# Attention scores turned to keys-on-partitions, with the row maxima found ten steps ahead

**Profiler page.** The page is one execution under the profiler, slowest core; times in us unless marked ns, Lnnn a source line. Parts: engine busy times, 40 slices in busy tenths (PEclk is TensorE's granted clock), DMA queues, the critical chain, the costliest instruction groups (busy, mean ns, idle before and its releaser), DMA issues.

```text
span 1046.2 us, 16547 instructions
## 1 busy us (share of the span) xinstructions
PE 957.9 (92%) x5500; PEld 829.5 (79%) x5501; DVE 456.4 (44%) x955; ACT 386.0 (37%) x678; POOL 327.2 (31%) x216
## 2 busy tenths in 40 slices
PE   6999989999999899999999997199999999999980
PEld 6898988989889788888788786188888888888860
DVE  4886878768878522322332223352222222222234
ACT  3554645546545433444344434122222222222210
POOL 1112021020221022122241134761052266764745
PEclk9998989989989999999999998599999999999995
DMA  4334243243446999930010015491192569987748
GB/s 119 94 79 119 66 121 84 78 118 89 104 110 172 297 291 291 291 87 1 17 64 1 1 41 171 162 320 49 41 310 91 201 231 365 306 294 245 263 127 275
DMA packets 144929, 161.76 MB, mean 155 GB/s; under 512 B 30720, under 2 KB 101888, under 8 KB 144896
## 3 DMA queue, kind: packets, MB, share of 16 engines
q1 hardware_dynamic: 118464, 96.30, 31.1%
q0 software_dynamic: 18368, 50.34, 15.5%
q10 hardware_dynamic: 8064, 14.68, 4.0%
HBM read 103.11 MB, written 51.90 MB: 148 GB/s over the span
## 4 chain that ended last, share of the span: by engine, by line
PE 77%; DMA 7%; DVE 6%; POOL 3%; issue 3%; SPq 2%; ACT 1%; POOLq 0%; DVEq 0%; ACTq 0%
PE ps_scores L1341 13%; PE ps_o L1365 13%; PE ps_o L1162 9%; DMA qk_raw<-in_k_dram 6%; PE ps_scores L1142 5%; PE ps_scores L1234 4%; PE ps_scores L1236 4%; PE ps_scores L1235 4%; PE ps_scores L1350 2%; PE ps_a L1150 2%; PE ps_prep L1101 2%; PE ps_b L1150 2%; PE ps_a L1221 2%; PE ps_a L1223 2%; PE ps_a L1222 2%
## 5 line engine op out<-in xcount | busy, mean ns | idle before, releaser
L489 POOL TENSOR_TENSOR w_lo<-w_raw,w_hi 128x2048 fp32r<-128x2048 f32 (+2 forms) x47 | 183.2, 3905 | 362.7 <-DMA w_raw<-in_moe_w_out_dram 274.2
L1162 PEld LDWEIGHTS ps_o<-v_in,probs_T 128*128 128x128 f32 x1152 | 142.5, 199 | 16.9 <-DVE probs_T L834 11.7
L1162 PE MATMUL ps_o<-v_in,probs_T 128*128 128x64 f32 x1152 | 148.4, 281 | 3.6 <-DVE probs_T L834 2.4
L510 POOL TENSOR_TENSOR h_gate<-h_quad,h_over 128x512 f32<-128x512 f32 x48 | 61.8, 1287 | 218.9 <-ACT h_quad L677 218.9
L1028 DVE TENSOR_SCALAR h_relu<-ps_scores 128x512 f32<-128x512 f32 x27 | 18.7, 691 | 235.0 <-PE ps_scores L1341 235.0
L824 DVE TENSOR_REDUCE row_max<-ps_scores 128x1 f32<-128x768 f32 x96 | 91.4, 952 | 15.1 <-PE ps_scores L1142 13.6
L637 ACT ACTIVATE probs<-ps_scores,row_bias,row_scale 128x768 f32<-128x768 f32 x96 | 95.6, 996 | 6.4 <-DVE row_bias L829 5.8
L900 DVE TENSOR_TENSOR gT_lo<-h_gate,gT_hi 128x512 fp32r<-128x512 f32 x48 | 33.2, 692 | 129.7 <-ACT gT_hi L680 129.7
L1365 PE MATMUL ps_o<-w_hi,h_T_hi 128*128 x216 | 87.2, 403 | 0.0
L1341 PE MATMUL ps_scores<-w_hi,x_T_hi 128*128 x216 | 85.0, 393 | 1.5 <-DVE x_T_lo L1023 1.5
L642 ACT COPY probs_T<-ps_b 128x384 f32<-128x384 f32 x96 | 46.0, 480 | 105.5 <-PE ps_b L1150 105.2
(11 more groups left out here) (203 smaller groups left out, 1824.0 us busy)
## 6 DMA issues: line engine op xcount, KB each, us to landing
w_raw<-in_moe_w_dram SPq DMA_DIRECT2D x32, 1024.0 KB, 6.7
w_hi<-in_moe_w_dram POOLq DMA_DIRECT2D x28, 1024.0 KB, 7.8
rows_dram<-zero_row SPq DMA_DIRECT2D x1, 26624.0 KB, 97.5
done_dram<-zero_row SPq DMA_DIRECT2D x1, 7936.0 KB, 125.0
x_rows<-rows_dram ACTq DMA_DIRECT2D x29, 256.0 KB, 4.0
done_dram<-y_rows ACTq DMA_DIRECT2D x27, 256.0 KB, 2.9
w_hi<-in_moe_w_in_dram POOLq DMA_DIRECT2D x8, 512.0 KB, 4.5
w_hi<-in_moe_w_out_dram POOLq DMA_DIRECT2D x8, 512.0 KB, 5.3
```

Source lines behind the costliest of these rows:

```text
L489: return pool.tensor_tensor(w_lo[:, slot, bass.ds(at, n)], w_raw[:, slot, bass.ds(at, n)], w_hi[:, slot, bass.ds(at, n)].bitcast(F32), ALU ...
L510: pool.tensor_tensor(gate[:], quad[:], over[:], ALU.add).then_inc(s_gate_made, 1)
L1162: ins = pe.matmul(ps_o[:, t * D:(t + 1) * D], PT[:, j, :], V[:, u, j, :], start=(j == 0), stop=(j == QT - 1))
```

**Starting point.**

| | us |
|---|---|
| median of 3 runs | 1050.04 (1044.74 to 1054.78) |
| profiled execution, own time | 1047.89 |
| its span in the trace | 1046.2 |
| TensorE matmuls busy | 957.9 (92%) |
| VectorE / ScalarE / GpSimd busy | 456.4 / 386.0 / 327.2 |
| first matmul of the feed-forward layer | 357.6 |

**Task.**

```python
q_bits = einsum('bhsd,dk->bhsk', q, proj) > 0        # 6 bits; k_bits likewise
mask = q_bucket[:, :, :, None] == k_bucket[:, :, None, :]
scores = where(mask, q @ k^T / sqrt(64), -1e9)
attn = exp(scores - max(scores))                     # a row without a match: all ones
attn = attn / (sum(attn) + 1e-9)
x = (attn @ v) as [1536, 512]
h = x @ w_in                                         # 2048 wide
x = gate(h) @ w_out     # h if h >= 1; 0 if h <= -1; else (h + 1)^2 / 4
noisy = x @ w_gate + log1p(exp(x @ w_noise)) * noise
out = sum over the top 2 experts of  weight * (relu(x @ w1[e]) @ w2[e])
```

**Patch.** A step now makes the scores transposed, 128 keys on partitions against 768 queries. The exponential of that goes straight into the product with the values, whose output is transposed too: 64 output columns and the row sums on partitions, 768 queries along the free axis, summed over the six steps of a head. As a maximum over keys is needed before the exponential, a first product of the high parts alone, queries on partitions, gives the row maxima ten steps ahead; they are turned on VectorE and moved by one transfer per head into a row of the operands, so that the shift is part of the contraction. The operand has four slots. The mask is made of bits that are compared in transposed form, and q is scaled by 2^-33 so that a mismatch outweighs it. Output rows are normalized on GpSimd, with the reciprocals spread by a trip through DRAM, and written to XT, the transposed X that the feed-forward layer reads. The first chunk of it is split during the attention. Seven of the eight pieces of w_out are loaded after the attention, and the last head is normalized during the feed-forward layer. All steps are unrolled. Cut to its core; lines of the removed functions are left out:

```diff
+    SHIFT = KS
+    KT = SHIFT + 1
+    STEPS = HEADS * QT
+    EXP_SCALE = float(D) ** -0.5 / SHRINK
+    UNMATCHED = -0.5
+    NO_SUM = 5e8
+    GUARD = 1e-9
+    LATE = 1
+    LEAD = 10
...
+        def due(g, ahead, *early):
+            for h, its in enumerate(early, 1):
+                if g - QT * h == -its:
+                    return h
+            h, odd = divmod(g + ahead, QT)
+            return h if odd == 0 and 0 <= h < HEADS and not 1 <= h <= len(early) else None
+        def s_bank(s):
+            return ps_st if s < QT and s % 2 else ps_s[:, 0:S]
+        def o_rows(n):
+            return slice(0, D) if n % 2 == 0 else slice(D, 2 * D)
+        def sum_row(n):
+            return D if n % 2 == 0 else 0
...
+            def copy_q_hi(h):
+                sp.wait_ge(s_hi_made, 2 * h + 1)
+                if h >= 2:
+                    sp.wait_ge(s_st_done, QT * (h - 1))
+                sp.dma_start(Bo[0:D, h % 2, 0:QT, :].bitcast(F32), A[0:D, h % 4, 0:QT, :].bitcast(F32)).then_inc(dup[h % 2], 16)
+            def load_shift(h):
+                sp.wait_ge(s_shift_turned, h + 1)
+                sp.dma_start(A[SHIFT:SHIFT + 1, h % 4, 0:QT, :].bitcast(F32), msT[0:QT, :]).then_inc(s_shift_in, 16)
+            def sums_to_columns(n):
+                sp.wait_ge(s_of_made, n + 1)
+                sp.dma_start(rsum[:, :], Of[sum_row(n):sum_row(n) + 1, 0:S]).then_inc(s_rs_in, 16)
+            def store_rr(n):
+                sp.wait_ge(s_rr_made, n + 1)
+                wait(sp, s_rr_in, 16 * n)
+                sp.dma_start(rr_dram.rearrange("(p r) -> p r", r=QT), rrec[:, :]).then_inc(s_rr_out, 16)
+            def spread_rr(n):
+                sp.wait_ge(s_rr_out, 16 * (n + 1))
+                wait(sp, s_xt_made, n)
+                sp.dma_start(Rr[o_rows(n), :], rr_dram[None, :].broadcast_to([D, S])).then_inc(s_rr_in, 16)
...
+            def normalize(n):
+                rows, b, kc, low = o_rows(n), n // H, n % H // 2, 0
+                pool.wait_ge(s_of_made, n + 1)
+                wait(pool, s_xt_made, n)
+                pool.tensor_scalar(meanv[rows], Of[rows, S:S + 1], 1.0 / (S + GUARD), None, ALU.mult).then_inc(s_mean_made, 1)
+                pool.wait_ge(s_rr_in, 16 * (n + 1))
+                pool.wait_ge(s_mean_made, n + 1)
+                pool.tensor_tensor(x0[rows, :], Of[rows, 0:S], Rr[rows, :], ALU.mult).then_inc(s_x0_made, 1)
+                pool.tensor_scalar(Rr[rows, :], Rr[rows, :], NO_SUM, meanv[rows, 0:1], ALU.is_gt, ALU.mult).then_inc(s_um_made, 1)
+                pool.wait_ge(s_x0_made, n + 1)
+                pool.wait_ge(s_um_made, n + 1)
+                at = b * S
+                while at < (b + 1) * S:
+                    ch, to = divmod(at, BANK)
+                    w = min(BANK - to, (b + 1) * S - at)
+                    last = pool.tensor_tensor(XT[rows, ch, kc, to:to + w], x0[rows, low:low + w], Rr[rows, low:low + w], ALU.add)
+                    at, low = at + w, low + w
+                last.then_inc(s_xt_made, 1)
+            for n in range(HEADS - 1):
+                if n < HALF0 + LATE:
+                    wait(pool, s_xt_made, n)
+                    first_weights(n)
+                    pool.wait_ge(s_win_split, min(n + 1, HALF0))
+                    wait(pool, s_wout_split, n + 1 - HALF0)
+                normalize(n)
+            pool.wait_ge(s_xt_made, HEADS - 1)
+            pool.wait_ge(s_pv_done, STEPS)
+            for i in range(LATE, HALF0):
+                out_weights_hi(i)
             def glue(m):
@@ -517,8 +638,15 @@
                 for c in range(2):
                     pool.indirect_dma_start(out=rows_dram, out_offset=bass.IndirectOffsetOnAxis(ap=pos[:, c, t:t + 1], axis=0),
                                             in_=X2[:, t, :], in_offset=None).then_inc(s_scattered, 16)
-            glue(0)
-            with pool.Fori(1, NF + F_XT) as m:
+            for m in range(HALF0):
+                glue(m)
+                if 1 <= m <= HALF0 - LATE:
+                    out_weights_lo(m + LATE - 1)
+            pool.wait_ge(s_gate_made, HALF0)
+            pool.wait_ge(s_wout_split, HALF0)
+            normalize(HEADS - 1)
+            pool.wait_ge(s_xt_made, HEADS)
+            with pool.Fori(HALF0, NF + F_XT) as m:
                 glue(m)
             for ch in range(1, NCH):
                 for f in range(F_XT, NF):
...
+            def raw_copy(h):
+                act.wait_ge(s_raw_ready, h + 1)
+                if h >= 3:
+                    act.wait_ge(s_lo_made, 2 * (h - 2))
+                    act.wait_ge(s_bits_ready, 2 * (h - 2))
+                act.copy(TB[:, h % 3, :, :].rearrange("p j t -> p (j t)"), ps_ab[:, 0:S]).then_inc(s_tb_copied, 1)
+            def hi_copy(h, x):
+                act.wait_ge(s_tb_copied, h + 1)
+                if h >= 4:
+                    act.wait_ge(s_st_done, QT * (h - 3))
+                to = A[0:D, h % 4, x * QT:(x + 1) * QT, :].rearrange("p j t -> p (j t)")
+                src = TB[x * D:(x + 1) * D, h % 3, :, :].rearrange("p j t -> p (j t)")
+                act.activation(to, src, ACT.Copy, scale=(SHRINK, 1.0)[x]).then_inc(s_hi_made, 1)
+            def k_hi_again(h):
+                if h >= 2:
+                    act.wait_ge(s_st_done, QT * (h - 1))
+                act.copy(Bo[D:2 * D, h % 2, QT:, :].rearrange("p j t -> p (j t)"),
+                         TB[D:2 * D, h % 3, :, :].rearrange("p j t -> p (j t)")).then_inc(s_khi_again, 1)
+            def exp(g):
+                act.wait_ge(s_st_done, g + 1)
+                if g >= 3:
+                    act.wait_ge(s_pv_done, g - 2)
+                if g == 0:
+                    act.wait_ge(s_operands_set, 1)
+                act.activation(Pf[:, g % 3, 0:S], ps_st, ACT.Exp, scale=EXP_SCALE).then_inc(s_exp_done, 1)
+            def evict(n):
+                act.wait_ge(s_pv_done, QT * (n + 1))
+                if n > 0:
+                    act.wait_ge(s_x0_made, n)
+                    act.wait_ge(s_mean_made, n)
+                    act.wait_ge(s_rs_in, 16 * n)
+                act.activation(Of[:, :], ps_po[:, 0:S + 2], ACT.Identity, bias=obias[:, n % 2:n % 2 + 1]).then_inc(s_of_made, 1)
+            act.dma_start(R[:, :, 0:D], q_d[0]).then_inc(s_raw_in, 16)
+            for g in range(FIRST_STEP, STEPS + 1):
+                if 0 <= g + 1 < STEPS:
+                    exp(g + 1)
+                if (n := due(g, -QT)) is not None:
+                    evict(n)
+                if (h := due(g, 19, 19, 16)) is not None:
+                    raw_copy(h)
+                if (h := due(g, 17, 17, 15)) is not None:
+                    hi_copy(h, 0)
+                if (h := due(g, 16, 16, 14)) is not None:
+                    hi_copy(h, 1)
+                if (h := due(g, 8, 4)) is not None:
+                    k_hi_again(h)
+                if CHUNK0 <= g < CHUNK0 + KC:
+                    x_hi(0, g - CHUNK0)
             act.wait_ge(s_const_made, 2)
...
+            def masks(h, x):
+                dve.wait_ge(s_bits_ready, 2 * h + 2)
+                if h == 0:
+                    dve.wait_ge(s_columns_made, 1)
+                if h >= 4:
+                    dve.wait_ge(s_st_done, QT * (h - 3))
+                to = A[D:KS, h % 4, x * QT:(x + 1) * QT, :].rearrange("p j t -> p (j t)")
+                at = (D, 0)[x]
+                ones_from = (c_q, c_k)[x]
+                dve.tensor_scalar(to, ps_ab[at:at + 2 * NBITS, 0:S], 0.0, ones_from[at:at + 2 * NBITS, 0:1],
+                                  ALU.is_gt, ALU.subtract).then_inc(s_masks_made, 1)
+            def q_lo(h):
+                dve.wait_ge(s_hi_made, 2 * h + 1)
+                if h >= 2:
+                    dve.wait_ge(s_st_done, QT * (h - 1))
+                dve.scalar_tensor_tensor(out=Bo[D:2 * D, h % 2, 0:QT, :].rearrange("p j t -> p (j t)"),
+                                         in0=TB[0:D, h % 3, :, :].rearrange("p j t -> p (j t)"), scalar=SHRINK,
+                                         in1=A[0:D, h % 4, 0:QT, :].rearrange("p j t -> p (j t)").bitcast(F32),
+                                         op0=ALU.mult, op1=ALU.subtract).then_inc(s_lo_made, 1)
+            def k_lo(h):
+                dve.wait_ge(s_khi_again, h + 1)
+                dve.tensor_tensor(Bo[0:D, h % 2, QT:, :].rearrange("p j t -> p (j t)"),
+                                  TB[D:2 * D, h % 3, :, :].rearrange("p j t -> p (j t)"),
+                                  Bo[D:2 * D, h % 2, QT:, :].rearrange("p j t -> p (j t)").bitcast(F32),
+                                  ALU.subtract).then_inc(s_lo_made, 1)
+            def row_max(s):
+                h, t = divmod(s, QT)
+                dve.wait_ge(s_s_done, s + 1)
+                dve.reduce_max(mx[:, h % 2, t:t + 1], s_bank(s), AX_X).then_inc(s_max_made, 1)
+            def row_shift(h):
+                dve.wait_ge(s_max_made, QT * (h + 1))
```

(125 more changed lines are left out.)

443 lines of the change are left out of this document (135 added, 308 removed).

**Effect.** Faster: a run takes 3.0% less time than it did.

The changed kernel takes 1014.3 us (median of 4 runs, 1013.25 to 1017.31) against 1050.9 us, 0.970 of the time before, with a 95% interval of 0.9648 to 0.9752. Its span in the trace is 1013.4 us.

What follows compares the result with a forecast made beforehand. TensorE was taken to bound the attention; steps of 2.8 instead of 3.50 us, less a later start, end it at 296 instead of 351 us. With hand-over costs repaid, net about 55 us less: 995 us, range 973 to 1022.

Steps and rivals of the forecast that it cites:

- TensorE sets the step: Attention: TensorE bounds it, busy 56.6 of 60 us before the change, which acts almost only there.
- The price of the new step: Attention step on TensorE: scores 0.65, maxima 0.32, values 1.29, preparation 0.33; 2.6 us at full clock, 2.8 with small waits.
- What was removed: Each attention step: six probability transpositions (0.66 us) and twelve weight-bound value instructions (1.45 us); per head, the mask transpositions.
- The 2.97 us taken for a full-clock step: Old attention: one step at full clock, read from 202.25 to 205.22 us, against 3.50 us on average.
- The end of the attention: First exponential delayed to about 30 us; 95 x 2.8 = 266 us bring the last to 296 instead of 351.
- the old step's low clock: Old attention: TensorE at a granted clock of 0.94, with a step of 3.50 us on average.
- The hand-over: Feed-forward start: immediate; late output weights and last normalization on GpSimd cost a few microseconds, repaid by dropped transpositions of X.
- The warned way to slower: Attention: scores, exponential, second ScalarE copy in series; 3.7 us a step, kernel 1080 us; slower by over 1%: chance 0.04.

Runs made afterwards that it cites:

- the two orders of issue changed: Changed kernel, SyncE issuing seven raw w_out pieces ahead of last head's reciprocals, GpSimd two high pieces before first gate, five after first two gates: 1005.73 us.
- the high pieces' issues alone changed: Changed kernel, GpSimd issuing two high pieces ahead of first gate, five behind it and the next; raw pieces stay behind last head's reciprocals: 1013.02 us.

**Why the prediction was right, and where it was not.**

**The outcome.** Forecast were 995 us (973 to 1022) and faster; measured are 1014.3 us against 1050.9, 36.6 us less where 55 were forecast. The main cause is the shorter step of the attention, 2.75 instead of 3.50 us for each of 96, which brings the last exponential from 351.3 to 295.7 us. It has two parts: 0.41 us is less work for TensorE, and 0.34 us is that the old step also held waits for k and matmuls at the half clock. With six transpositions per step put back on TensorE, the last exponential came at 349.7 us and the kernel took 1065.6 us. By the traces, 26 of the 58 us by which the feed-forward layer starts earlier were lost behind the attention.

**TensorE sets the step: right.** It was said that TensorE bounds the attention before and after. The changed kernel keeps it busy 59.9 of 60 us (120 to 180 us). Cutting 512 columns per step from the product for the maxima made the kernel 1000.3 us and the last exponential 16.0 us earlier. The limit behind it is near: with those columns gone, 36 steps in the middle took 2.73 us as before, because the copy of a head's sums waited for GpSimd.

**The price of the new step: right, and a little low.** The sum was 2.6 us at full clock: 0.65 for the transposed scores, 0.32 for the maxima, 1.29 for the f32 value product and 0.33 of preparation. While preparation and maxima both run, a step takes 2.72 us. The rows below are from the changed kernel:

```profile
203.40 0.51 PE L1198 MATMUL ps_scores<-op_a 76*128 76x512 f32 x2
...
203.75 1.46 PE L1226 MATMUL ps_po<-probs,v_sums 128*128 128x512 f32 x4
...
208.46 1.46 PE L1226 MATMUL ps_po<-probs,v_sums 128*128 128x512 f32 x4
...
209.75 0.82 PE L1172 MATMUL ps_ab<-ident,qk_raw 128*128 128x128 f32 x6
```

The maxima take 0.35 us (203.40 to 203.75), the value product 1.29 (208.46 to 209.75). A step without preparation is 2.35 us, which leaves 0.71 for the transposed scores, and 2.72 - 2.35 = 0.37 is preparation. The Trainium skill, in "FP8 and Floating Point Precision", section "TensorE Precision Notes", says that a true fp32 product takes four passes through the array. The trace agrees: four passes of 770 columns at 0.215 us per 512 are 1.29 us.

**What was removed: one of two items saved nothing.** The twelve old value instructions were listed as 1.45 us, which is their duration with its tail. By the distance between starts they took 1.28 us in the kernel before, and the new value product takes 1.29:

```profile
202.25 1.45 PE L1162 MATMUL ps_o<-v_in,probs_T 128*128 128x64 f32 x12
203.53 0.50 PE L1092 MATMUL ps_prep<-ident,qk_raw 128*128 128x128 f32 x3
203.86 0.49 PE L1150 MATMUL ps_a<-ident,probs 128*128 128x128 f32 x3
204.19 0.49 PE L1150 MATMUL ps_b<-ident,probs 128*128 128x128 f32 x3
204.44 0.59 PE L1142 MATMUL ps_scores<-op_a 76*128 76x512 f32 x2
```

What TensorE no longer does are the six transpositions, 0.58 us here (203.86 to 204.44) and 0.61 by the kernel with them put back. The 2.97 us taken for a full-clock step held 0.33 us of preparation, so without it the old step is 2.64 us and the new one 2.35. With all preparation the old step at full clock is 3.19 us (exponentials at 60.34 and 79.46 us, six steps) and the new one 2.72, so preparation became 0.18 us cheaper as well. That adds up: 0.58 for the transpositions, 0.18 of preparation and 0.07 of the scores (0.78 before, 204.44 to 205.22), less 0.35 for the maxima, are the 0.47 us by which a full step fell.

**The end of the attention: right by two misses that cancel.** First exponential at about 30, last at 296 us were forecast; 34.2 and 295.7 came. The start was 4 us too late, and 95 steps of 2.75 instead of 2.8 us gave 4.5 us back. Nor is the average what it was said to be, a full step with small waits and a clock a little under full: the first 18 steps take 3.32 us each, with stretches at the half clock, and the last 11, for which the maxima and the preparation are already done, 2.18. The late start lies partly in SyncE's queue: the first head's shift was turned by 24.0 us, but its transfer was issued at 30.48, behind q and k of a later head; no run isolates this.

**Two parts of the saving were not told apart.** The prediction priced removed work and took the old step's low clock as given. The kernel before, with q and k only issued ahead of the weight transfers, ended its exponentials at 319.2 us, 32.1 us earlier, at full clock, with 3.16 us per step, and took 1026.6 us. So of the 0.75 us saved per step 0.34 were k arriving late and the half clock that followed, which need nothing of the new scheme; 0.41 us, 39 us in all, are TensorE's work, and 15 us of that go into the longer start. In the kernel's time the reordered old kernel stands 24.7 us below the old one, and the new scheme 12.3 us below that.

**The hand-over: the step that failed.** The prediction let the late output weights and the last head's normalization cost "a few microseconds" and had the dropped transpositions of X repay them. The feed-forward layer took 303.0 instead of 285.5 us, 17.5 us more, although 32 of the 48 dropped transpositions had stood inside it, some 3.5 us at 0.11 us each (an estimate). So the cost was some 21 us and not a few. GpSimd makes its gates, and the gates waited behind seven transfer issues of 5.1 us, behind a raw piece that SyncE issued only at 323 us, after the last head's reciprocals, and behind 7.9 us of normalization. TensorE waited 6.5, 3.5 and 4.5 us at these three gates, and then ran at the half clock; of the first wait, 3.0 us remain when the issues are spread, and 2.3 us were there before the change. With the two orders of issue changed and the work the same, the layer took 295.6 us and the kernel 1005.7; with the high pieces' issues alone changed, 299.8 and 1013.0; with the normalization split over three gates as well, 288.9 and 1003.5 us. By the medians only both orders together gain clearly (8.6 us); the 1.3 us of the high pieces alone and the last 2.2 us lie within the spread of the runs and are seen in the traces only.

**The experts: not foreseen.** They took 8.6 us more, 7.2 of it one wait of TensorE for VectorE. VectorE works through a chain of small routing operations there, while GpSimd splits weights beside it, and some of the operations last until such a split ends. In the changed kernel three did, for 2.84, 5.52 and 4.37 us; in the kernel before two, for 1.14 and 4.18 us:

```profile
647.45 2.84 DVE L1127 TENSOR_SCALAR r_done_row<-r_sums 128x8 f32<-128x8 f32 x1
650.33 5.52 DVE L1128 TENSOR_TENSOR r_match<-iota_e,expert_of 128x192 f32<-128x192 f32 x1
...
656.66 0.18 DVE L1132 SCALAR_TENSOR_TENSOR r_rank<-expert_of,posf 128x24 f32<-128x24 f32 x1
```

```profile
688.80 1.14 DVE L1047 TENSOR_SCALAR r_done_row<-r_sums 128x8 f32<-128x8 f32 x1
689.97 0.36 DVE L1048 TENSOR_TENSOR r_match<-iota_e,expert_of 128x192 f32<-128x192 f32 x1
...
691.14 4.18 DVE L1052 SCALAR_TENSOR_TENSOR r_rank<-expert_of,posf 128x24 f32<-128x24 f32 x1
```

The upper rows are from the changed kernel, the lower from the kernel before. The third long operation of the changed kernel is a sum of 128 x 24 elements (0.18 us before). Over these four operations the chain became 7.1 us longer, about the length of the wait. No part of the change touches these operations; the likeliest reading, which no run isolates, is that the moments at which GpSimd's splits fall on the chain moved. All six other kernels that were run, the old scheme with reordered loads among them, had a wait of 6.9 to 8.3 us there. The trace of the kernel before has none. Whether its other runs had one isn't known.

**The warned way to slower** was the one PSUM buffer of the transposed scores, which could run scores, exponential and a copy in series. It did not: TensorE waited for an exponential once, 0.3 us, and an exponential took 0.81 us and not 1.0.

**What to carry to other kernels.**

Before new work is priced against an old step, ask of the old step how much of it is the engine's work at full clock, and how much is a wait with the slow matmuls after it: the second part may come back by a change of order in a queue. Work moved out of a saturated stage is not free at the next one; look which engine makes that stage's operand for each tile, and put nothing in front of it: no burst of transfer issues, no split that waits for data, no block longer than the slack of one tile. In an in-order queue, a transfer that waits for a late result holds up those behind it, though they are ready.

**What the runs showed of the hardware.**

The granted clock fell behind some short waits. In the trace before, TensorE waited 1.89 us for k and then ran at half clock; the timeline:

```profile
92.13 0.90 PE L1092 MATMUL ps_prep<-ident,qk_raw 128*128 128x128 f32 x3 [1.89 <-DMA qk_raw<-in_k_dram]
...
95.39 2.66 PE L1162 MATMUL ps_o<-v_in,probs_T 128*128 128x64 f32 x12
...
101.05 1.58 PE L1162 MATMUL ps_o<-v_in,probs_T 128*128 128x64 f32 x12
```

The same twelve instructions take 2.66 us and then again 1.58; the granted clock was 0.61 from 90 to 95 us, 0.50 to 100 and 0.87 to 105, so these 15 us lost 0.39, 0.50 and 0.13 of 5 us each, 5.1 us in all, behind a wait of 1.9. Not every such wait does this: in the changed kernel with narrower maxima, TensorE waited 8.6 us in six times between 120 and 215 us, up to 1.9 us at once, and the granted clock was 1.00 from 115 to 215 us. The Trainium skill tells of such a chain, a wait for a transfer, then slow matmuls, in "TensorE: Matmul & The Clock Gate", section "HAM oscillation — how this bites in real kernels"; the trace of the kernel before agrees in kind.

VectorE stood still beside GpSimd. The low part of a gate takes 0.69 us, and 2.2 when GpSimd splits weights at the time; a small sum in the experts' routing takes 0.18 us in the kernel before and 4.37 after, ending with GpSimd's split of 4.50; all rows are from the changed kernel:

```profile
336.43 2.40 POOL L572 TENSOR_TENSOR w_lo<-w_raw,w_hi 128x1024 fp32r<-128x1024 f32 x1
...
337.15 2.22 DVE L980 TENSOR_TENSOR gT_lo<-h_gate,gT_hi 128x512 fp32r<-128x512 f32 x1 [2.79 <-ACT gT_hi L798]
...
658.35 4.50 POOL L572 TENSOR_TENSOR w_lo<-w_raw,w_hi 128x2048 fp32r<-128x2048 f32 x1 [2.04 <-DMA w_hi<-in_moe_w_dram]
...
658.53 4.37 DVE L1150 TENSOR_TENSOR mix_by_order<-r_mix_pick 128x24 f32<-128x24 f32 x1
```

The Trainium skill, in "SBUF — State Buffer", section "SBUF: two separate sides", has VectorE and GpSimd share a pair of ports as an exclusive lock, taken also by a VectorE operation with two SBUF inputs; these rows agree, both operations having two SBUF inputs. With the low part held 1.5 us longer, TensorE waited 0.9 to 1.2 us behind some of these low parts: twice in the changed kernel and with the high pieces alone moved, three times with both orders changed, four times with the normalization split as well.
